# Tail positions in a spatial gating product: high and low parts in the rows of one product

### What is the reference?

```python
def _moe2_ref(x, w_in, g_ln, w_sg, b_sg, w_out) -> np.ndarray:
    h = x @ w_in                                    # x: (4, 576, 512), w_in: (512, 1024)
    h = gelu_tanh(h)
    u, v = (h[..., :d_ff // 2], h[..., d_ff // 2:])  # 512 columns each
    mu = np.mean(v, axis=-1, keepdims=True)
    var = np.mean((v - mu) ** 2, axis=-1, keepdims=True)
    v_n = (v - mu) / np.sqrt(var + 1e-06) * g_ln
    v_s = np.einsum('ts,bsd->btd', w_sg, v_n) + b_sg[None, :, None]   # w_sg: (576, 576)
    gated = u * v_s
    return (x + gated @ w_out).astype(np.float32)
```

### What does the change do?

The tail chunk of `v_hat` is laid out anew. Its first plane holds the even batch's high part in rows 0 to 63 and its low part in rows 64 to 127; its second plane holds the odd batch's low part in rows 0 to 63 and its high part in rows 64 to 127. The tail chunk of `wsT` holds the tail weights in both halves of its rows, high in one plane and low in the other, and no zeros. The tail then takes two products: (high, low) x high weights, and (high, low) x low weights, which adds low x low as well. The clears of `wsT` are gone, as is its sixth chunk.

```diff
-        wsT = sbuf2(m2, "wsT", [P, 2, NTT + 1, S], f32r)
+        wsT = sbuf2(m2, "wsT", [P, 2, NTT, S], f32r)
...
-            pool.wait_ge(fc2, (NBLK - 1) * NF + SG2 + 1)
-            nc.gpsimd.memset(wsT[0:TAIL, :, NTT, :].bitcast(f32), 0.0).then_inc(zero2, 1)
-            nc.gpsimd.memset(wsT[TAIL:P, :, NT, :].bitcast(f32), 0.0).then_inc(zero2, 1)
...
                     if c == 0:
-                        act.wait_ge(zero2, 2)
+                        act.wait_ge(fc2, (NBLK - 1) * NF + SG2 + 1)
...
-                    nc.scalar.activation(wsT[TAIL:P, 0, NTT, :], wsT[0:TAIL, 0, NT, :].bitcast(f32), ACT.Copy).then_inc(wsT_hi, 1)
+                    nc.scalar.activation(wsT[TAIL:P, 0, NT, :], wsT[0:TAIL, 0, NT, :].bitcast(f32), ACT.Copy).then_inc(wsT_hi, 1)
...
-                    nc.vector.tensor_copy(wsT[TAIL:P, 1, NTT, :], wsT[0:TAIL, 1, NT, :].bitcast(f32)).then_inc(wsT_lo, 1)
+                    nc.vector.tensor_copy(wsT[TAIL:P, 1, NT, :], wsT[0:TAIL, 1, NT, :].bitcast(f32)).then_inc(wsT_lo, 1)
...
-                nc.vector.tensor_copy(v_hat[:, 0, t, :], v_act[:, s, :]).then_inc(vhat_hi, 1)
+                if t < NT:
+                    nc.vector.tensor_copy(v_hat[:, 0, t, :], v_act[:, s, :]).then_inc(vhat_hi, 1)
+                    dve.wait_ge(vhat_hi, n + 1)
+                    nc.vector.tensor_tensor(v_hat[:, 1, t, :], v_act[:, s, :], v_hat[:, 0, t, :].bitcast(f32),
+                                            ALU.subtract).then_inc(vhat_lo, 1)
+                    return
+                halves = ((0, 0, TAIL), (1, TAIL, 0))
+                for a, high, _ in halves:
+                    last = nc.vector.tensor_copy(v_hat[high:high + TAIL, a, NT, :], v_act[high:high + TAIL, s, :])
+                last.then_inc(vhat_hi, 1)
                 dve.wait_ge(vhat_hi, n + 1)
-                nc.vector.tensor_tensor(v_hat[:, 1, t, :], v_act[:, s, :], v_hat[:, 0, t, :].bitcast(f32),
-                                        ALU.subtract).then_inc(vhat_lo, 1)
+                for a, high, low in halves:
+                    last = nc.vector.tensor_tensor(v_hat[low:low + TAIL, a, NT, :], v_act[high:high + TAIL, s, :],
+                                                   v_hat[high:high + TAIL, a, NT, :].bitcast(f32), ALU.subtract)
+                last.then_inc(vhat_lo, 1)
...
                         for c in range(NTT):
-                            w_chunk = c if c < NT else NT + b % 2
-                            for a, w in ((0, 0), (1, 0), (0, 1)):
+                            for a, w in ((0, 0), (1, 0), (0, 1)) if c < NT else ((b % 2, 0), (b % 2, 1)):
                                 mm = nc.tensor.matmul(wide_ps[j % 2][:, half, 0:HALF], v_hat[:, a, c, P * j:P * j + P],
-                                                      wsT[:, w, w_chunk, HALF * half:HALF * (half + 1)],
+                                                      wsT[:, w, c, HALF * half:HALF * (half + 1)],
                                                       start=first, stop=(c == NT and w == 1))
```

More of the change, by code:

```diff
@@ L375, in attention_and_mlps @@
         wsT_lo = sem("wsT_lo")
-        zero2 = sem("zero2")
         bsg_done = sem("bsg_done")
```

### What does the profiler show before the change?

The page is one execution under the profiler, slowest core; times in us unless marked ns, Lnnn a source line. Parts: engine busy times, 40 slices in busy tenths (PEclk is TensorE's granted clock), DMA queues, the critical chain, the costliest instruction groups (busy, mean ns, idle before and its releaser), DMA issues.

```text
span 988.5 us, 16984 instructions
## 1 busy us (share of the span) xinstructions
PE 960.1 (97%) x5929; PEld 854.7 (86%) x5929; DVE 553.8 (56%) x1027; ACT 435.9 (44%) x954; POOL 257.4 (26%) x340
## 2 busy tenths in 40 slices
PE   3899999999999989999999999999999999999998
PEld 3889999999999878889888888888888998989897
DVE  5899999999999974433322132113224654563623
ACT  2889999999999942321211011011213221212111
POOL 5567886788677000000000000000000101010100
PEclk9899999999999999999999999999999999999999
DMA  3211112111110122310000000000300001001011
GB/s 89 60 39 36 48 36 60 36 48 36 48 48 20 48 86 93 100 65 1 1 1 1 1 0 0 0 0 3 128 22 1 1 1 43 2 22 33 1 44 53
DMA packets 36361, 33.33 MB, mean 34 GB/s; under 512 B 9760, under 2 KB 30368, under 8 KB 36192
## 3 DMA queue, kind: packets, MB, share of 16 engines
q1 hardware_dynamic: 36320, 32.77, 10.8%
HBM read 28.04 MB, written 4.72 MB: 33 GB/s over the span
## 4 chain that ended last, share of the span: by engine, by line
PE 94%; DVE 4%; issue 1%; ACT 0%; DMA 0%; POOL 0%; SPq 0%; DVEq 0%; POOLq 0%
PE hid_ps L1345 20%; PE acc_ps L1359 20%; PE scores_ps L1199 9%; PE ring_ps L1244 8%; PE ring_ps L1212 7%; PE wide_ps L1470 6%; PE wide_ps L1451 5%; PE bank_ps L1431 5%; PE bank_ps L1484 5%; PE ring_ps L1167 4%; PE ring_ps L1226 1%; DVE prob_lo L869 1%; PE ring_ps L1257 1%; PE xT_ps L1269 1%; PE bank_ps L1404 1%
## 5 line engine op out<-in xcount | busy, mean ns | idle before, releaser
L1345 PE MATMUL hid_ps<-xT,W1s 128*128 128x512 f32 (+1 forms) x960 | 210.2, 369 | 1.7 <-DVE xT L939 1.7
L1359 PE MATMUL acc_ps<-W2s,hid 128*128 128x512 f32 x864 | 210.5, 391 | 0.0
L1345 PEld LDWEIGHTS hid_ps<-xT,W1s 128*128 128x128 f32 x960 | 168.7, 188 | 33.6 <-DVE xT L939 1.7
L1024 DVE SCALAR_TENSOR_TENSOR hid<-hid_ps,hid 128x512 fp32r<-128x512 f32 (+1 forms) x80 | 51.1, 638 | 251.6 <-ACT hid L736 251.6
L1359 PEld LDWEIGHTS acc_ps<-W2s,hid 128*128 128x128 f32 x864 | 160.6, 188 | 32.5 <-DVE hid L1024 0.2
L736 ACT ACTIVATE hid<-hid_ps 128x512 fp32r<-128x512 f32 (+1 forms) x80 | 44.5, 556 | 303.1 <-PE hid_ps L1345 303.1
L869 DVE TENSOR_TENSOR prob_lo<-ring_ps,prob_hi 128x512 fp32r<-128x512 f32 x192 | 122.9, 646 | 16.4 <-ACT prob_hi L666 15.8
L860 DVE TENSOR_REDUCE nmax<-scores_ps 128x1 f32<-128x576 f32 (+1 forms) x160 | 118.1, 746 | 11.2 <-PE scores_ps L1199 7.9
L1199 PE MATMUL scores_ps<-stack 128*128 128x288 f32 (+1 forms) x640 | 122.2, 314 | 0.7 <-ACT stack L633 0.7
L653 ACT ACTIVATE E<-scores_ps,nmax 128x576 f32<-128x576 f32 (+1 forms) x160 | 119.0, 744 | 4.9 <-DVE nmax L860 4.1
L666 ACT ACTIVATE prob_hi<-ring_ps 128x512 fp32r<-128x512 f32 x192 | 109.8, 572 | 5.3 <-PE ring_ps L1212 3.2
(11 more groups left out here) (119 smaller groups left out, 1231.4 us busy)
## 6 DMA issues: line engine op xcount, KB each, us to landing
w_raw<-in_w SPq DMA_DIRECT2D x32, 256.0 KB, 3.0
qk_raw<-in_q SPq DMA_DIRECT2D x16, 256.0 KB, 2.6
qk_raw<-in_k SPq DMA_DIRECT2D x16, 256.0 KB, 2.8
v_raw<-in_v SPq DMA_DIRECT2D x16, 256.0 KB, 2.6
out<-out_sb SPq DMA_DIRECT2D x14, 256.0 KB, 2.2
w_raw<-in_win SPq DMA_DIRECT2D x4, 512.0 KB, 4.7
wsg_raw<-in_wsg SPq DMA_DIRECT2D x1, 1152.0 KB, 5.3
w_raw<-in_wout SPq DMA_DIRECT2D x2, 512.0 KB, 3.8
```

Of the source, the lines that this page charges most:

```text
L1345: mm = nc.tensor.matmul(hid_ps[:, f % 2, 0:cols], W1s[:, slot1(f), w, c, :], xT[:, x, c, 0:cols], start=first, stop=(c == DC - 1 and x == 1))
L1359: mm = nc.tensor.matmul(acc_ps[:, t, :], hid[:, f % 2, x, P * t:P * t + P], W2s[:, slot2(f), w, :], start=(f == 0 and x == 0 and w == 0), ...
```

### How fast was the old version?

| | |
|---|---|
| time, median of 3 | 989.63 us (989.43 to 989.83) |
| span of the profiled execution | 988.5 us |
| its granted TensorE clock, mean | 0.995 |
| TensorE busy | 960.1 us, 97% |
| VectorE busy | 553.8 us, 56% |
| ScalarE busy | 435.9 us, 44% |
| GpSimd busy | 257.4 us, 26% |
| chain that ended last, share of TensorE | 94% |
| idle time of ScalarE before L765 that the clears of wsT (L610, L611) ended | 4.4 us, once |
| granted clock, 954 to 971 us (spatial product of batch 3) | 1.00 |

### What happened to the run time?

The kernel needs nearly the same time, 0.45% less.

The changed kernel takes 984.94 us (median of 4 executions, 984.49 to 985.67), the kernel before 989.73 us (4 executions, 989.43 to 989.95). The ratio is 0.9955, with a 95% interval of 0.9943 to 0.9968: 4.8 us less. The profiled execution took 984.49 us and has a span of 982.7 us.

What follows compares the result with a forecast made beforehand. The prediction took the kernel to be bound by TensorE where the change acts, its spatial products running back to back. It summed 989.63 - 4.28 (32 fewer products) + 0.05 (possible new wait) = 985.4 us, range 984.8 to 986.3.

Steps and rivals of the forecast that it cites:

- 32 products at 134 ns, all on the path: Spatial step on TensorE: two tail products instead of three, 32 fewer over four batches, 4.3 us saved.
- The price: Time taken per spatial product on TensorE: 64.5 us for 480, or 134.4 ns each, though one is listed with 295 ns.
- Half-height operations on VectorE cost as much as full ones, and nobody pays: Tails of batches 0 and 2: 0.43 + 0.69 = 1.1 us more VectorE work each, neither paid.
- The working for batch 0: Batch 0's v_hat: begins at 773.4 us, needed at 793.5; five tiles at some 2.7 us leave over 8 us.
- The clears of wsT are worth nothing: Two clears go, 2.1 us of GpSimd for which ScalarE waited but TensorE did not: no gain.
- A new wait of about 0.1 us at the last outputs: First output product at the end: 0.27 us saved uses up the gT correction's 0.24 margin; about 0.1 us may be lost.
- the sum: Whole kernel: 989.63 us less 4.28 for the products plus 0.05 for the possible wait, 985.4 us.

### Why was the prediction right?

The forecast was 985.4 us, 984.8 to 986.3; the kernel took 984.94 us against 989.73 us. **The main cause is the number of products: 32 fewer on a TensorE that had no idle time ahead of them.** Each batch's spatial product went from 15.91 us for 120 products to 14.85 us for 112, 4.24 us over four batches, and the way from the start of the second MLP to the end shrank by 4.21 us. With a third tail product put back and all else of the change kept, the kernel took 989.16 us, the same as before (ratio 0.9998, 0.9989 to 1.0008). With the old layout and one of its three tail products left out, it took 985.25 us, like the change.

Point by point:

- *32 products at 134 ns, all on the path.* It held. The chain gives 132.6 ns each (15.91 us / 120), so 4.24 us where 4.28 were taken. The price came from the busy time of the group divided by its count; the listed mean of 295 ns would have forecast 9.4 us. It is also the number of products that counts and not how many rows hold something: the old tail products ran on 128 rows of which 64 were zeros in wsT, and the products with all rows in use cost the same 132.6 ns (14.85 us / 112). The Trainium skill, page "TensorE: Matmul & The Clock Gate", section "Why this matters for your kernels", says that a single product over 32 rows takes the same time as one over 128. No run here shows that, since every spatial product ran on 128 rows.
- *Half-height operations on VectorE cost as much as full ones, and nobody pays.* It held. To write the two parts of a tail to different rows, VectorE makes two copies and two subtractions on 64 partitions in place of one of each on 128; each took 0.42 and 0.69 us, against 0.43 and 0.69. VectorE idled 2.69 us before the outputs of batch 1 instead of 3.82, and batch 0's tail was ready 8.0 us before TensorE loaded it. The working for batch 0 was loose: v_hat begun at 773.4 us and needed at 793.5, less five tiles of 2.7 us, leaves 6.6 us and not "over 8". The trace has 9.1 us before the change (the split ended at 784.33 us, the first weights were loaded at 793.46) and 8.0 after it, so nothing hung on that. The Trainium skill, page "VectorE: DVE Perf Modes", section "Why `tensor_reduce` can't reduce along partition axis", calls each of the 128 partition lanes an independent pipeline; the trace agrees, with 686 ns for a subtraction on 64 partitions and 693 ns on 128.
- *The clears of wsT are worth nothing.* It held: with the two clears put back the kernel took 985.32 us, and the way from the second MLP's start to the end was 218.59 us, against 218.66 without them. ScalarE lost 1.4 us there; TensorE loaded its next weights at the same distance.
- *A new wait of about 0.1 us at the last outputs.* It came, but its working misread the margin. The first output product of the last batch needs VectorE's correction of gT, the subtraction that makes the low parts of the gated values. That ended 0.24 us before TensorE loaded the product's weights, and the forecast took all 0.24 us as spare, which against 0.27 us saved in the last block leaves a wait of only 0.03. In the kernels with 28 and with 26 products for a block of 128 columns (30 before) the load starts 0.11 us after the correction and no earlier, so only 0.13 us were spare, and 0.14 us of wait are due. The last outputs took 13.77 us instead of 13.66, so 0.11 us were lost, where the sum had 0.05. The loss belongs to the count: it was 13.66 us with 30 products, 13.75 to 13.77 with 28, 13.90 with 26. That the sum of 4.23 us meets the 4.21 us of the chain so closely is in part luck: the price was 0.04 us too high, the loss 0.06 us too low, and the products after the other three batches became 0.11 us shorter, which the forecast did not have.
- *What the forecast left out.* The medians differ by 4.79 us and the sum gave 4.23. The difference is not in the changed part. In the profiled executions the second MLP began at 765.63 us before and at 764.04 after, and in four variants of the two kernels between 765.17 and 765.81. The first 41 us are where they part: in the stretch from 30 to 40 us the granted clock was 0.66 before and in all four variants, and 0.83 in the profiled execution of the change. In steps of 1 us it is 0.50 in every one from 31 to 37 us before, and in every one from 32 to 35 us after. Before, TensorE had waited 2.8 us for VectorE up to 30.93 us; after, 3.0 us up to 30.56 us, and it then worked at 1.00 until about 32 us. The same 13 pieces of TensorE's work in the chain there took 9.74 us before (30.93 to 40.67 us) and 8.42 us after (30.56 to 38.98 us), as the rows below show. With the 0.37 us by which they began earlier, the changed kernel is 1.69 us ahead at that point, and 1.59 us at the start of the second MLP.
- *What the change is worth.* Two other kernels with 28 products for a block, the old layout with one tail product left out and the new one with the clears put back, were compared with 13 executions of the kernel before on one chip, and gained 4.2 us (989.49 against 985.25 and 985.32). So I take some 4.2 us as the worth of the change. The clocks on record point the same way for the rest. Of those 13 executions, the six with a mean granted clock of 0.998 took 988.31 to 989.69 us (median 989.06), and the six with 0.997 took 989.20 to 990.85 us (median 989.90); one with 0.996 took 990.09 us. The changed kernel's two executions at 0.998 took 984.83 and 985.06 us, 4.1 us less than the 989.06. The clocks of the four executions of the kernel before behind the 4.79 us are not on record, so that the rest of it is the start of the kernel is likely and not shown.

The chain of the kernel before, then of the kernel after, first and last rows of the stretch:

```profile
30.93 0.54 PE ring_ps L1167 x3
...
40.67 0.03 issue
```

```profile
30.56 0.39 PE ring_ps L1174 x3
...
38.98 0.05 issue
```

The windows of the kernel before, then of the kernel after, then of the one with the clears put back, 30 to 40 us (us; busy us and count of TensorE, weight loads, VectorE, ScalarE, GpSimd; granted clock; DMA share, GB/s):

```profile
30.00:40.00 10.00, 9.07 (x57) 8.77 (x58) 7.04 (x14) 7.57 (x17) 8.27 (x10) 0.66 0.12 31
```

```profile
30.00:40.00 10.00, 9.39 (x69) 8.93 (x69) 7.81 (x15) 8.98 (x22) 8.64 (x11) 0.83 0.14 31
```

```profile
30.00:40.00 10.00, 8.89 (x55) 8.59 (x56) 7.08 (x14) 7.42 (x17) 8.08 (x10) 0.66 0.13 31
```

A granted clock of 0.50 is the lower of the two levels, 1.2 GHz, and 1.00 the higher, 2.4 GHz. A mean of 0.66 or 0.83 is a stretch in which the clock stood at the lower level for two thirds or one third of the time: more matmuls got done in the same 10 us (69 against 57 and 55).

### What carries over to other kernels?

Where a stage keeps TensorE busy without a gap, count its instructions and price each with the group's busy time over its count, or with a piece of the chain over its count; its listed duration overlaps with its neighbours'. When products are made of split parts and a chunk fills only half the rows, the other half can hold the second part: it saves one product in three of that chunk, if the weights stand in both halves and the engine that writes the parts has time for twice the operations, each as long as a full one. And look at the one place where the faster engine next meets a slower one: here the slower engine was done 0.24 us ahead, of which 0.13 us were spare, the saving in the last block used them up at once, and the next saving of the same size already lost 0.26 of its 4.28 us.

### What did the runs show of the hardware that was not expected?

Early in the kernel, where all programs are the same, the stretch at the lower clock differs in length between executions: 30 to 40 us at a mean of 0.66 in five profiled executions and 0.83 in one, which is worth 1.3 us there (9.74 against 8.42 us for the same work). The 13 executions of the kernel before on one chip spread over 2.5 us (988.31 to 990.85), the 10 with the third product put back over 1.3 us, and among the 13 those with the lower mean granted clock tended to be longer (medians 989.90 us at 0.997, 989.06 us at 0.998). A difference of half a microsecond between medians of four is therefore not to be read as an effect; the distance between two pieces of the chain is, since it repeated within 0.07 us (218.66, 218.61 and 218.59 us; 222.87 and 222.93 us).
